# Pooled attention, an MLP and routed experts: an earlier fold of batch 0's values, and a second bank for six score parts

**Profiler page.** The page is one execution under the profiler, slowest core; times in us unless marked ns, Lnnn a source line. Parts: engine busy times, 40 slices in busy tenths (PEclk is TensorE's granted clock), DMA queues, the critical chain, the costliest instruction groups (busy, mean ns, idle before and its releaser), DMA issues. The chain is left out here.

```text
span 1368.0 us, 20173 instructions
## 1 busy us (share of the span) xinstructions
PE 1310.6 (96%) x6984; PEld 1129.9 (83%) x6984; DVE 717.3 (52%) x1748; ACT 499.6 (37%) x952; POOL 234.6 (17%) x214
## 2 busy tenths in 40 slices
PE   5899999999999999999999999999689999999997
PEld 4678888888888999999999999999567888888776
DVE  6845555455331227655577655676866222222833
ACT  4646545445353422222222222223355232223733
POOL 4934343141210200000000000000200000000000
PEclk9999999999999999999999999999889999999999
DMA  8754564544322660322102332021677111111821
GB/s 226 203 160 125 165 166 129 149 126 131 90 82 70 217 253 32 109 104 93 69 35 94 116 117 93 20 90 71 228 245 275 39 43 43 47 39 40 300 70 41
DMA packets 136033, 162.22 MB, mean 119 GB/s; under 512 B 45042, under 2 KB 90098, under 8 KB 135952
## 3 DMA queue, kind: packets, MB, share of 16 engines
q1 hardware_dynamic: 130112, 147.63, 34.2%
q0 software_dynamic: 5120, 12.19, 2.3%
q10 hardware_dynamic: 720, 1.35, 0.3%
HBM read 109.05 MB, written 56.98 MB: 121 GB/s over the span
## 5 line engine op out<-in xcount | busy, mean ns | idle before, releaser
L1229 DVE TENSOR_TENSOR g_lo<-g_full,g_hi 128x384 fp32r<-128x384 f32 x192 | 119.3, 621 | 279.3 <-ACT g_hi L1064 279.3
L767 PE MATMUL p_h<-x_hi,win_hi 128*128 128x384 f32 x768 | 264.3, 344 | 0.5 <-DVE x_lo L1224 0.5
L767 PE MATMUL p_h<-x_hi,win_lo 128*128 128x384 f32 x768 | 258.9, 337 | 0.0
L767 PE MATMUL p_h<-x_lo,win_hi 128*128 128x384 f32 x768 | 257.7, 336 | 0.0
L1062 ACT ACTIVATE g_full<-p_h 128x384 f32<-128x384 f32 x192 | 94.0, 490 | 415.7 <-PE p_h L767 415.5
L797 PE MATMUL p_y<-wout_hi,g_hi 128*128 128x512 f32 x576 | 230.9, 401 | 0.0
L797 PE MATMUL p_y<-wout_hi,g_lo 128*128 128x512 f32 x576 | 227.3, 395 | 0.0
L797 PE MATMUL p_y<-wout_lo,g_hi 128*128 128x512 f32 x576 | 226.7, 394 | 0.0
L1329 DVE CUSTOM_DVE_ANT_0 product<-rows,w_score 128x512 f32<-128x512 f32 x297 | 186.7, 688 | 0.0
L1732 PE MATMUL pe_y<-e,hT 128*128 128x512 f32 x672 | 170.1, 402 | 4.7 <-DVE hT L1813 4.7
L1721 PE MATMUL pe_h<-e,exT 128*128 128x512 f32 x672 | 169.1, 401 | 1.5 <-DVE exT L1798 1.5
(11 more groups left out here) (170 smaller groups left out, 1378.1 us busy)
## 6 DMA issues: line engine op xcount, KB each, us to landing
e_raw<-in_moe_w SPq DMA_DIRECT2D x64, 512.0 KB, 5.1
xT_hi<-x_hi SPq DMA_DIRECT2D x24, 384.0 KB, 3.4
xT_lo<-x_lo SPq DMA_DIRECT2D x24, 384.0 KB, 4.0
y_half<-y_sb SPq DMA_DIRECT2D x12, 768.0 KB, 4.1
x_hi<-xT_hi SPq DMA_DIRECT2D x12, 768.0 KB, 6.0
x_lo<-xT_lo SPq DMA_DIRECT2D x12, 768.0 KB, 7.6
rows<-y_half SPq DMA_DIRECT2D x12, 768.0 KB, 4.6
out<-rows SPq DMA_DIRECT2D x12, 768.0 KB, 3.6
```

The costliest lines, as they stand in the source:

```text
L767: last = nc.tensor.matmul(p_h[s % 2][:, 0:BT], win[pw][:, slot, ch * P:(ch + 1) * P], x[px][:, ch, cols], start=ch == 0 and i == 0, stop=c ...
L1229: nc.vector.tensor_tensor(g[s % G_RING][1][:], g_full[s % 2][:], g[s % G_RING][0][:].bitcast(F32), ALU.subtract).then_inc(g_lo_done, 1)
```

**Timings so far.**

- time, median of 3: 1373.27 us (1369.97 to 1373.37)
- profiled execution: its own time, and its span: 1369.74 us, 1368.0 us
- TensorE busy: 1310.6 us (96%)
- VectorE busy: 717.3 us (52%)
- ScalarE busy: 499.6 us (37%)
- GpSimd busy: 234.6 us (17%)
- DMA in the first slice of 34 us: 226 GB/s

**Computes.**

```python
k_p = k.reshape(B, H, Sp, 8, D).mean(axis=3)          # 576 keys pooled to 72
v_p = v.reshape(B, H, Sp, 8, D).mean(axis=3)
scores = scale * q @ k_p.T
attn = softmax(scores)                                 # rows of 72
x = (attn @ v_p) as [4608 tokens, 512]
h = x @ w_in;  y = (h * sigmoid(h)) @ w_out            # 512 -> 2048 -> 512
# then: tokens with y @ w_skip > 0 go to one of 8 experts
# (512 -> 1024 relu -> 512), scaled by the gate, added to y
```

**Modification.** Two things. The second half of batch 0's values (`raw_first[2]`, heads 4 to 7) is loaded ahead of the third query tile, and the first half (`raw_first[1]`, folded by GpSimd) after it; VectorE's fold of the second half moves from behind the third inverse to the place ahead of the first shift. And parts 9 to 14 (batch 1, tiles 0 to 2) use `p_s` and `p_t` by turns, where all of batch 1 used `p_s`; such a part waits for the shift of the part two before it, not one, and for all of batch 0's probability copies out of `p_t`. From part 15 on the wait and the bank are as they were.

```diff
@@ -332,9 +332,15 @@
+            def between(u):
+
+                return PARTS <= u < PARTS + 6
+
 
             def score_bank(u):
-                return (p_s, p_h[0], p_h[1])[u % 3] if u < PARTS else p_s
+                if u < PARTS:
+                    return (p_s, p_h[0], p_h[1])[u % 3]
+                return p_t if between(u) and (u - PARTS) % 2 else p_s
@@ -464,9 +470,9 @@
                 load_first(0, k_v, 0, 1)
                 load_queries(0, 0)
                 load_queries(0, 1)
+                load_first(2, v_v, 0, 1)
+                load_queries(0, 2)
                 load_first(1, v_v, 0, 0)
-                load_queries(0, 2)
-                load_first(2, v_v, 0, 1)
                 load_queries(0, 3)
@@ -598,6 +604,9 @@
                     if n == 0:
                         after(pe, shifted, part - 2)
+                    elif between(part):
+                        pe.wait_ge(shifted, part - 1)
+                        pe.wait_ge(pT_copied, PARTS)
                     else:
                         pe.wait_ge(shifted, part)
@@ -1416,6 +1425,7 @@
                 fold_keys(0, 0)
                 fold_keys(0, 1)
+                fold_first_values()
                 shift(0, 0, 0)
@@ -1425,7 +1435,6 @@
                 shift(0, 2, 1)
                 invert(0, 1)
                 invert(0, 2)
-                fold_first_values()
                 shift(0, 3, 0)
```

**Forecast.** VectorE was taken to set the pace more than TensorE in the first 65 us, TensorE after; an opening loss of 0.3 us, made up by the banks, summed to 0 of 1373.27 us; predicted 1372.8 us, range 1367.5 to 1376.5.

**Effect.** Run time stayed within half a per cent, up by 0.29%.

| | before | after |
|---|---|---|
| time, median of 13 | 1373.27 us (1369.61 to 1374.03) | 1376.60 us (1374.99 to 1377.51) |
| ratio | | 1.0029, interval 1.0022 to 1.0037 |
| profiled execution: time, span | 1369.74, 1368.0 us | 1376.00, 1374.3 us |
| TensorE busy | 1310.6 us | 1316.4 us |
| first matmul of the first MLP step starts | 31.93 us | 35.08 us |

The kernel became slower by about 3.3 us of median. 1376.60 us lies 0.1 us above the forecast's range of 1367.5 to 1376.5, and 3.8 us above the forecast itself. The two profiled executions lie 6.3 us apart, nearly twice the distance of the medians: the profiled execution of the kernel before was one of the fastest of its kind (3 of its 13 runs are under 1370.5 us, the others above 1372), and the last experiment bears on why. Of the 6.3 us between the traces, 5.7 have arisen by 71 us, and 0.6 us come behind it.

A forecast was written before the change was run, and what follows sets the result against it.

The forecast's parts named there:

- VectorE sets the pace in the opening: In the first 65 us VectorE sets the pace more than TensorE; only what the opening gains or loses reaches the end.
- the shifts start 1.4 us later: Opening: VectorE's fold of batch 0's values runs from about 14.1 to 16.5 us, so shifts start some 1.4 us later.
- GpSimd's first normalisation slips by about 2 us: Opening: GpSimd's half of the values comes 832 KB, about 3.8 us, later, so its first normalisation slips by about 2 us.
- the third normalisation, made shorter, all but makes up for the late shifts: Opening: the third normalisation ends near 26.8 us rather than 26.36, a loss of 0.3 us, made up by the banks.
- the 4.1 us that the fold leaves behind the third inverse: VectorE's 4.1 us from 24.18 to 28.32 come free, beside which GpSimd's normalisation took 2.02 us.
- a sum of 0: Whole kernel: the opening's loss of 0.3 us and the banks' gain of about 0.3 us give 0 of 1373.27 us.
- the second bank is worth 0.3 us of its 2.1: Near 52.90 us the 2.11 us wait goes, the next grows from 1.2 to about 3.2; about 0.3 us gained at the end.
- The strongest other side: Folds no longer slow each other; all 3.3 us of waits and 1.5 us of opening go: 1368.5 us; faster 0.09.

The follow-up runs named there:

- the last experiment: The kernel before, with GpSimd's last addition for batch 1's second half of values made to wait for a VectorE key addition near 56 us: 1370.76 us against 1373.00, ratio 0.9987.

**Why the prediction was wrong.**

The main cause: the new order of loads and folds in the opening. With it alone, without the second bank, the time was 1.0022 times that of the kernel before (1.0012 to 1.0031); with the second bank alone it was 1.0008 times (0.9999 to 1.0017). The fold of batch 0's values stands ahead of the first shifts, where its data aren't there yet: VectorE waits for them until 14.47 us and folds until 16.87. GpSimd's half of the values comes 4.4 us later, too. So the first matmul of the first MLP step starts at 35.08 instead of 31.93 us, 3.15 us late, and the median is 3.3 us longer. No run has the fold's new place without the new load order, or the other way round, so the shares of these two aren't told apart.

**That VectorE sets the pace in the opening: right in part.** From 24.14 to 30.79 us TensorE had no idle time, and its own queue set the pace. But there was hardly any slack behind it to take up the late start, since VectorE, for which TensorE waits there, is itself late: with the new order alone the lateness was 3.42 us at the first MLP matmul and 3.26 us near 58 us, behind two waits of TensorE for shifts of 0.44 and 1.97 us.

**That the shifts start 1.4 us later: right in kind, 1.7 us measured** (16.79 against 15.06). That GpSimd's first normalisation slips by about 2 us: 2.88 measured (22.94 against 20.06).

**That the third normalisation, made shorter, all but makes up for the late shifts (its end near 26.8 us instead of 26.36, "a loss of 0.3 us"): this is the step that failed.** It ended at 27.95, 1.59 us late, and the first MLP matmul came 7.13 us behind it instead of 5.57, 1.56 us later again: together the 3.15 us. The forecast took the third normalisation for what TensorE waits for, and let the 4.1 us that the fold leaves behind the third inverse pay for the late shifts. The normalisation did become shorter by 0.87 us (1.15 against 2.02), but TensorE wasn't waiting for it: it was busy without a break from the transposes behind the first normalisation to the first values product at 30.79. Two things were missing in the sum:

- TensorE's clock. TensorE stood idle 1.11 us for the first late shift, and its transposes went at the lower level, 1.07 us for four, until about 27.6 us; in the kernel before they took 0.60 to 0.63 from 17.7 us on. So the first values product came 2.84 us behind the end of the third normalisation instead of 1.06. With spare transposes in both idle times the clock stayed up, and the first MLP matmul came at 34.29 us, 0.79 us earlier. TensorE then waited for the second normalisation (0.87 us), still not for the third.
- GpSimd's fold, itself put off by 4.4 us (18.50 against 14.08). It now holds the first normalisation, and runs beside the first inverse, where an addition of VectorE takes 1.22 us instead of 0.17. The shift behind that is 2.5 us late and not 1.7 (22.37 against 19.90). With most of GpSimd's fold left out, the first normalisation came 1.0 us earlier and the first MLP matmul 0.6 us (34.49).

These two hold the same shift, and each hides the other. With the new order alone the addition happened to take 0.17 us, and the shift started at 22.35 all the same: it waited 0.70 us for scores that TensorE made at the lower level. With the clock kept up, the addition still took 1.22 us. No run took away both, so the 0.79 us are the clock's with the slow addition left in, and how the other 2.36 us divide between late shifts, GpSimd's fold and the rest stays open.

The sum has two slips besides, small against the miss: from 26.36 to 26.8 are 0.44 us and not 0.3, and a sum of 0 gives 1373.27, while the forecast of 1372.8 lies 0.5 us lower without a term for it.

**That the second bank is worth 0.3 us of its 2.1: right that hardly anything reaches the end, and the 0.3 us aren't there either.** With the second bank alone the wait of 2.11 us falls to 0.32, and waits of 2.29 and 1.10 us follow, the first behind the long addition of VectorE told of below; the granted clock falls to 0.66 between 60 and 70 us; the time is not shorter.

**The strongest other side, that all the waits go (1368.5 us),** didn't come. That VectorE and GpSimd slow each other was right (VectorE's addition of 0.17 us took 1.22), but the change moved where they meet and didn't part them.

**The profile that the sum started from was not that of the median run.** The profiled execution took 1369.74 us, 3.5 under the median, and near 56 us it shows an addition of VectorE of 0.41 us that took 3.44 to 3.49 us in the traces of the changed kernel and of each half of the change. When GpSimd's addition beside it was made to wait, the kernel before ran in 1370.76 us instead of 1373.00 (ratio 0.9987, 0.9978 to 0.9997). If, as that suggests, most executions of the kernel before have the long addition too, it doesn't enter the loss of 3.3 us; but it nearly doubles the difference of the two traces. The changed kernel is 3.04 us behind at the last first-maximum ahead of that addition (57.62 against 54.58) and 5.87 at the next (62.30 against 56.43). VectorE then makes up 1.2 us and loses it again, waiting 1.40 us for the next keys: their load, into the buffer that this addition frees, was issued at 62.4 instead of 56.3 us.

**What to carry to other kernels.**

Before moving work into an engine's idle time, put the landing of its data beside that time: an idle gap that ends before the data land is no gap, and what waits behind it is shifted by landing plus work. A delay at the head of such an opening isn't taken up by later waits where the engine waited for is as late. Before giving a share of a loss to one of two things that hold the same step, take away both: taken away singly, each hides behind the other. And compare the profiled execution's own time with the median before taking single durations from it.

**What the runs showed of the hardware.**

VectorE's addition with both inputs in SBUF (72x256, 0.41 us alone) took 3.44 us when GpSimd's addition had started 0.03 us before it, and 0.41 when it had started 0.02 us before; in the second case GpSimd's took 1.02 us instead of 0.73. In the first VectorE ended only at 62.37, behind three GpSimd instructions that followed one another from 58.90 to 62.09. The Trainium skill, in "SBUF — State Buffer", section "SBUF: two separate sides", says that of a VectorE instruction with two SBUF inputs and a GpSimd instruction that reads SBUF the one that starts first gets the shared ports for the whole instruction, and the other blocks. The traces agree that one of the two is held up (3.44 us against 0.41, 1.02 against 0.73). They don't show that the first comer wins, since GpSimd's is recorded first in both cases, by 0.02 and 0.03 us; and here the loser ended only behind three instructions, not one.

TensorE's clock can fall in the middle of an opening and rise for work that nobody needs. With four spare transposes of the identity put into its first idle time, sets of four transposes took 0.60 us at 18 us and 1.07 us behind an idle time of 2.90 us at 23.7 us (granted clock 0.50 from 24 to 28 us, the lower of the two levels, 1.2 and not 2.4 GHz); with sixteen more put into that time they took 0.60 to 0.63 us from there on.
